# Rounding and splitting the attention queries in six pieces per pair of heads, with queries and keys in separate transfers

## The diff under test

The queries of a pair are rounded (ACT) and split (DVE) in six pieces of 256, 256 and 128 columns per head. Slot s handles the pieces that the group of slot s + 2 reads; the first head of the first pair is done before slot 0. The scores of every group wait for their own pieces, where before the first and third group of a pair waited for a whole head. A piece may be written once the group that read the same columns a pair ago has been scored. The transfer of a head's queries and keys becomes two, with semaphores of their own; the keys of a head are requested in the slots of before, its queries one slot later, and at the start the keys go first.

```diff
--- before.py
+++ after.py
@@ -44,6 +44,17 @@
     def evacs_to(s):
         return EVACS_PAIR * (s // 5) + FIRST_EVAC[s % 5] + (2 if s % 5 == 2 else 1)
+
+
+
+    Q_PIECES = ((0, 0, 256), (0, 256, 512), (0, 512, 640), (1, 512, 640), (1, 0, 256), (1, 256, 512))
+    Q_GROUP = (0, 1, 2, 2, 3, 4)
+    Q_LAST = (3, 6)
+
+    def q_pieces(s):
+
+        p, grp = divmod(s + 2, 5)
+        return [(p, i) for i, g in enumerate(Q_GROUP) if g == grp and p < PAIRS and not (p == 0 and i < 3)]
     def free_after(h):
@@ -181,7 +192,7 @@
         f_in, logged, summed, parted, cum_saved = (sem(n) for n in ("f_in", "logged", "summed", "parted", "cum_saved"))
         g_in = sem("g_in")
-        qk_in = [sem("qk_in_A"), sem("qk_in_B")]
+        q_in, k_in = [sem("q_in_A"), sem("q_in_B")], [sem("k_in_A"), sem("k_in_B")]
         v_in = sem("v_in")
         cum_in = [sem("cum_in_A"), sem("cum_in_B")]
         qa_ready, qb_ready = sem("qa_ready"), sem("qb_ready")
@@ -259,11 +270,15 @@
         @block.sync
         def _(sp):
-            def load_qk(h):
+            def load_q(h):
                 if h >= 2:
-                    sp.wait_ge(qb_ready, h - 1)
+                    sp.wait_ge(qb_ready, 6 * (h // 2 - 1) + Q_LAST[h % 2])
+                sp.dma_start(qk_raw[:, h % 2, 0:QW], qk[h, :, 0:QW]).then_inc(q_in[h % 2], 16)
+
+            def load_k(h):
+                if h >= 2:
                     sp.wait_ge(k_ready, h - 1)
-                sp.dma_start(qk_raw[:, h % 2, :], qk[h]).then_inc(qk_in[h % 2], 16)
+                sp.dma_start(qk_raw[:, h % 2, QW:QW + S], qk[h, :, QW:QW + S]).then_inc(k_in[h % 2], 16)
             def load_v(p):
                 if p >= 1:
@@ -298,7 +313,8 @@
             sp.dma_start(first[:, 2 * P:FT * P], w3t[0, :, 2 * P:FT * P]).then_inc(w3_in[0], 16)
             load_wout(1)
             load_wout(2)
-            load_qk(1)
+            load_k(1)
+            load_q(1)
             load_v(0)
             sp.wait_ge(padded, 4)
@@ -316,12 +332,14 @@
                     load_cum(2 * p + 1)
                     copy_k(2 * p + 1)
                 if grp == 0 and p + 1 < PAIRS:
-                    load_qk(2 * p + 2)
+                    load_k(2 * p + 2)
                     load_v(p + 1)
                 if s < FT - 2:
                     load_w3(s + 2)
                 if s == 2:
                     sp.dma_start(g_col[:, :], g).then_inc(g_in, 16)
+                if grp == 1 and p + 1 < PAIRS:
+                    load_q(2 * p + 2)
                 if s in (9, 10):
                     sp.wait_ge(cum_saved, 16)
@@ -329,10 +347,11 @@
                         sp.wait_ge(cum_in[h], 32)
                     load_w12(s - 9)
                 if grp == 2 and p + 1 < PAIRS:
-                    load_qk(2 * p + 3)
+                    load_k(2 * p + 3)
                 if grp == 3 and p + 1 < PAIRS:
                     load_cum(2 * p + 2)
                     copy_k(2 * p + 2)
+                    load_q(2 * p + 3)
                 if s in (12, 17, 22):
                     sp.wait_ge(w34_ps, {12: 4, 17: 6, 22: FT}[s])
@@ -366,7 +385,7 @@
                 side = h % 2
                 raw = qk_raw[:, side, QW:QW + S]
-                pool.wait_ge(qk_in[side], 16 * (h // 2 + 1))
+                pool.wait_ge(k_in[side], 16 * (h // 2 + 1))
                 if h >= 2:
                     pool.wait_ge(score_ps, free_after(h))
                 pool.tensor_copy(ka[:, side, :], raw).then_inc(k_hi, 1)
@@ -468,14 +487,13 @@
                 a, b = 2 * p, 2 * p + 1
                 if s in (0, 2):
                     pe.wait_ge(padded, 3 if s == 0 else 7)
+                pe.wait_ge(qb_ready, 6 * p + (1, 2, 4, 5, 6)[grp])
                 if grp == 0:
-                    pe.wait_ge(qb_ready, a + 1)
                     pe.wait_ge(k_ready, a + 1)
                     pe.wait_ge(cum_in[0], 16 * (p + 2))
                     if p >= 1:
                         pe.wait_ge(kb_in[0], 16 * p)
                 if grp == 2:
-                    pe.wait_ge(qb_ready, b + 1)
                     pe.wait_ge(k_ready, b + 1)
                     pe.wait_ge(cum_in[1], 16 * (p + 2))
                     if p >= 1:
@@ -684,12 +702,13 @@
         @block.scalar
         def _(act):
-            def head_q(h):
-
-                act.wait_ge(qk_in[h % 2], 16 * (h // 2 + 1))
-                if h >= 2:
-                    act.wait_ge(score_ps, free_after(h))
-                act.activation(qa[:, h % 2, 0:QW], qk_raw[:, h % 2, 0:QW], ACT.Copy, scale=-SCALE).then_inc(qa_ready, 1)
+            def q_piece(p, i):
+
+                side, c0, c1 = Q_PIECES[i]
+                act.wait_ge(q_in[side], 16 * (p + 1))
+                if p >= 1:
+                    act.wait_ge(score_ps, units_to(5 * (p - 1) + Q_GROUP[i]))
+                act.activation(qa[:, side, c0:c1], qk_raw[:, side, c0:c1], ACT.Copy, scale=-SCALE).then_inc(qa_ready, 1)
             def exp(s):
                 for i in range(len(UNITS[s % 5])):
@@ -800,13 +819,15 @@
                         gate_hi_part(GATE_STEP[n])
             act.dma_start(cum[:, 0, :], f).then_inc(f_in, 16)
-            act.dma_start(qk_raw[:, 0, :], qk[0]).then_inc(qk_in[0], 16)
+            act.dma_start(qk_raw[:, 0, QW:QW + S], qk[0, :, QW:QW + S]).then_inc(k_in[0], 16)
+            act.dma_start(qk_raw[:, 0, 0:QW], qk[0, :, 0:QW]).then_inc(q_in[0], 16)
             act.wait_ge(warm, 1)
             act.activation(row_inv[:, 0:1], row_sum[:, 0:1], ACT.Ln).then_inc(warm, 1)
             act.wait_ge(clipped, 2)
             act.activation(cum[:, 2, :], cum[:, 1, :], ACT.Ln).then_inc(logged, 1)
-            head_q(0)
+            for i in range(3):
+                q_piece(0, i)
             act.wait_ge(padded, 1)
             for part in range(2):
@@ -826,16 +847,12 @@
                     b_piece(m)
                 if 1 <= s <= GROUPS:
                     pT_hi_part(s - 1)
-                if s == 0:
-                    head_q(1)
                 if s <= B_SLOT:
                     weights(s)
                 for m in late:
                     b_piece(m)
-                if grp == 0 and 1 <= p < PAIRS:
-                    head_q(2 * p + 1)
-                if grp == 3 and p + 1 < PAIRS:
-                    head_q(2 * p + 2)
+                for p, i in q_pieces(s):
+                    q_piece(p, i)
                 if s == B_SLOT - 1:
                     xs_hi(0)
             copy_o(GROUPS - 1)
@@ -882,10 +899,11 @@
         @block.vector
         def _(dve):
-            def head_q_lo(h):
-                dve.wait_ge(qa_ready, h + 1)
-                dve.scalar_tensor_tensor(qb[0:64, h % 2, 0:QW], qk_raw[0:64, h % 2, 0:QW], -SCALE,
-                                         qa[0:64, h % 2, 0:QW].bitcast(F32), ALU.mult, ALU.subtract).then_inc(qb_ready, 1)
+            def q_lo_piece(p, i):
+                side, c0, c1 = Q_PIECES[i]
+                dve.wait_ge(qa_ready, 6 * p + i + 1)
+                dve.scalar_tensor_tensor(qb[0:64, side, c0:c1], qk_raw[0:64, side, c0:c1], -SCALE,
+                                         qa[0:64, side, c0:c1].bitcast(F32), ALU.mult, ALU.subtract).then_inc(qb_ready, 1)
             def bias_and_min(s):
@@ -1041,7 +1059,8 @@
             dve.wait_ge(parted, 1)
             dve.tensor_tensor(cum_parts[:, LO, :], cum[:, 0, :], cum_parts[:, HI, :].bitcast(F32),
                               ALU.subtract).then_inc(parted, 1)
-            head_q_lo(0)
+            for i in range(3):
+                q_lo_piece(0, i)
             pad(1)
             for s in range(SLOTS):
                 p, grp = divmod(s, 5)
@@ -1056,16 +1075,12 @@
                     invert_sums(s)
                 if 1 <= s <= GROUPS:
                     pT_lo_part(s - 1)
-                if s == 0:
-                    head_q_lo(1)
                 if s <= B_SLOT:
                     weights(s)
                 for m in late:
                     b_piece(m)
-                if grp == 0 and 1 <= p < PAIRS:
-                    head_q_lo(2 * p + 1)
-                if grp == 3 and p + 1 < PAIRS:
-                    head_q_lo(2 * p + 2)
+                for p, i in q_pieces(s):
+                    q_lo_piece(p, i)
                 if s == B_SLOT - 1:
                     xs_lo(0)
             add_o(GROUPS - 1)
```

## The program it belongs to

```python
scores = scale * np.matmul(q, k.transpose(0, 1, 3, 2))
cum = np.cumsum(np.log(np.clip(f, 0.0001, 1.0)), axis=-1)
scores = np.where(causal, -1e9, scores + cum[:, :, :, None] - cum[:, :, None, :])
scores = scores - np.max(scores, axis=-1, keepdims=True)
attn = np.exp(scores)
x = np.matmul(attn / (attn.sum(-1, keepdims=True) + 1e-09), v)   # heads side by side: 2304 x 512
h = ((x @ w1) * (x @ w2)) @ w3 @ w_out                           # first feed-forward stage
xn = h / np.sqrt(np.mean(h * h, -1, keepdims=True) + 1e-06) * rms_g
out = (silu(xn @ w_gate) * (xn @ w_val)) @ moe2_w_out            # second stage
```

## Where the time went without the edit

| | before |
|---|---|
| time, median of 3 runs | 994.32 us (992.89 to 994.57) |
| the profiled execution's own time | 992.57 us |
| its span | 990.8 us |
| PE matmul busy | 978.1 us, 99% of the span |
| PE weight loads busy | 910.1 us, 92% |
| DVE busy | 494.7 us, 50% |
| ACT busy | 418.3 us, 42% |
| POOL busy | 236.3 us, 24% |
| share of PE in the chain that ended last | 94% |

### Profiler output for the unedited kernel

How to read it: one execution, slowest core, us unless ns; L and a number is a source line. 1 busy time by engine, 2 the same in 40 slices (tenths; PEclk the granted TensorE clock), 3 DMA queues, 4 the chain that set the end, 5 groups by cost and what they waited for, 6 DMA issues and landing times.

```text
span 990.8 us, 17131 instructions
## 1 busy us (share of the span) xinstructions
PE 978.1 (99%) x6378; PEld 910.1 (92%) x6378; DVE 494.7 (50%) x1260; ACT 418.3 (42%) x1017; POOL 236.3 (24%) x312
## 2 busy tenths in 40 slices
PE   7999999999999999999999999999999999999998
PEld 3666899999999999999999999999999999999997
DVE  6788877777777777535567532112112112112211
ACT  4677766566666666434335433113112113112111
POOL 7568665344344434163000000000000000000000
PEclk9999999999999999999999999999999999999999
DMA  8533412222222220031022201001001001001001
GB/s 321 174 141 107 159 50 78 77 77 76 78 71 77 77 78 13 2 97 32 2 71 101 85 1 33 1 1 33 0 0 32 0 0 32 0 0 32 0 0 32
DMA packets 26379, 55.47 MB, mean 56 GB/s; under 512 B 2637, under 2 KB 11981, under 8 KB 26313
## 3 DMA queue, kind: packets, MB, share of 16 engines
q1 hardware_dynamic: 26056, 53.91, 16.7%
q10 hardware_dynamic: 256, 0.70, 0.2%
HBM read 45.30 MB, written 4.87 MB: 51 GB/s over the span
## 4 chain that ended last, share of the span: by engine, by line
PE 94%; DVE 2%; POOL 1%; DMA 1%; issue 1%; ACT 1%; SPq 0%; POOLq 0%; DVEq 0%; ACTq 0%
PE ps L648 30%; PE ps L581 20%; PE ps L658 15%; PE ps L596 10%; PE ps L511 4%; PE ps L560 4%; PE ps L497 4%; PE ps L536 3%; PE ps L527 2%; PE ps L489 2%; PE ps L541 1%; DVE xs L960 1%; DMA wout<-w_out 0%; PE ps L614 0%; POOL wtile L410 0%
## 5 line engine op out<-in xcount | busy, mean ns | idle before, releaser
L648 PE MATMUL ps<-xc,wtile 128*128 128x384 f32 x1728 | 311.1, 336 | 0.0
L648 PEld LDWEIGHTS ps<-xc,wtile 128*128 128x128 f32 x1728 | 301.6, 188 | 5.1
L581 PE MATMUL ps<-xs,wtile 128*128 128x256 f32 x1728 | 226.7, 283 | 0.1
L581 PEld LDWEIGHTS ps<-xs,wtile 128*128 128x128 f32 x1728 | 213.5, 189 | 1.6 <-DVE xs L960 0.3
L1080 DVE TENSOR_TENSOR prod_c<-ps,prod_c 128x384 f32<-128x384 f32 x72 | 40.2, 558 | 293.2 <-PE ps L648 293.2
L658 PE MATMUL ps<-wod,uc 128*128 128x512 f32 x648 | 160.6, 393 | 0.0
L658 PEld LDWEIGHTS ps<-wod,uc 128*128 128x128 f32 x648 | 120.5, 188 | 23.6 <-DVE uc L1083 1.3
L405 POOL TENSOR_SCALAR probs<-probs,row_inv 128x128 f32<-128x128 f32 (+2 forms) x144 | 81.4, 577 | 189.8 <-DVE row_inv L917 189.5
L596 PE MATMUL ps<-us,w 128*128 128x256 f32 x864 | 115.8, 283 | 0.9 <-DVE us L1014 0.9
L699 ACT ACTIVATE probs<-probs,row_min 128x128 f32<-128x128 f32 (+2 forms) x144 | 83.9, 583 | 67.8 <-DVE row_min L907 66.7
L851 ACT ACTIVATE prod_c<-ps 128x384 f32<-128x384 f32 x72 | 35.4, 492 | 180.4 <-PE ps L648 180.4
(11 more groups left out here) (82 smaller groups left out, 1033.0 us busy)
## 6 DMA issues: line engine op xcount, KB each, us to landing
qk_raw<-qk SPq DMA_DIRECT2D x31, 608.0 KB, 3.9
w_raw<-w_gv SPq DMA_DIRECT2D x12, 512.0 KB, 3.2
v_raw<-v_l SPq DMA_DIRECT2D x16, 320.0 KB, 4.3
out<-act_T SPq DMA_DIRECT2D x18, 256.0 KB, 2.7
kb<-ka SPq DMA_DIRECT2D x30, 144.0 KB, 2.3
w_raw<-w SPq DMA_DIRECT2D x8, 512.0 KB, 5.4
w3T<-w3t SPq DMA_DIRECT2D x7, 512.0 KB, 6.0
wo_raw<-wo SPq DMA_DIRECT2D x12, 256.0 KB, 2.7
```

Of the source, the lines that this page charges most:

```text
L581: mm = pe.matmul(ps[:, up_bank(n), j * CB:(j + 1) * CB], up_w(t, a, j, kt), xs[:, c % 2, b, kt, :], start=(kt == 0 and x == 0), stop=(kt = ...
L648: mm = pe.matmul(ps[:, slot + j, 0:CC], up_w(t, a, j, kt), xc[:, b, kt, :], start=(kt == 0 and x == 0), stop=(kt == KT - 1 and x == 2))
```

## A guess before measuring

The prediction took PE's own work to bound the kernel. Added DVE and ACT work off the path, a small possible gain and about 0.3 us start delay summed to -0.5 to +0.3 us of 994.32: 994.1 us, range 992.6 to 995.4.

## Measured

About level: a run takes 0.22% more time than it did.

| | before | changed |
|---|---|---|
| time, median of 20 runs | 993.56 us (992.30 to 995.37) | 995.39 us (993.63 to 997.75) |
| ratio to before (95% interval) | 1 | 1.0022 (1.0016 to 1.0028) |
| the profiled execution's own time | 992.57 us | 995.41 us |
| its span | 990.8 us | 993.6 us |
| PE matmul busy | 978.1 us | 979.3 us |

By the ratio the change is slower by 0.22%, about 2.2 us (993.56 x 0.0022); the two medians are 1.83 us apart.

A forecast was written before the change was run, and what follows sets the result against it.

The forecast's parts named there:

- the sum behind the range: Whole kernel: the forecast's terms together came to -0.5 to +0.3 us of 994.32 us.
- About 0.3 us more per head on DVE, some 10 us over 32 heads: Query split on DVE: three pieces take an estimated 1.1 us against one 0.85 us operation; by same overhead on ACT.
- Both have 9 us or more free in every 40 us, so this added work is off the path: Attention, DVE and ACT: some 10 us added on each over 32 heads fits in their free time, costing PE nothing.
- no row showed PE waiting for a query: Attention: profile rows list no PE wait for queries, given as support that the added work is off the path.
- The keys arrive earlier, but PE is held by w_out; the delay is about 0.3 us: Start: first head's split delays DVE's clearing of the second buffer about 0.3 us, behind which w_out's last quarter is requested.
- PE does bound the steady part: Steady attention: PE's own work is the bound, busy 40.00 of 40.00 us; DVE has 30.86, ACT 25.34.
- smoother bursts: Late weight product: smoother order returns at most PE's 0.6 and 0.4 us waits, part of that held by POOL's load.
- The strongest other way that was named: Stretch before 110 us: smoothing DVE and ACT bursts could bring some 3 us, to 991.3 us; faster by over 0.2%: 0.13.

## Review

### Why the prediction was wrong

The change made the kernel 0.22% slower (995.39 us against 993.56 us, ratio 1.0016 to 1.0028); the prediction was no change, with 994.1 us as the likeliest time and 995.4 us as the upper end. That 995.39 us still lies below that end is luck: the sum behind the range held no more than 0.3 us of loss.

**The main cause.** A piece that DVE begins behind a subtraction on POOL waits for its end, and what PE needs next stands behind the pieces in DVE's program order. In the traces PE reaches the same scores 2.70 us later than before, and this lag has two parts of about equal size, both by way of DVE.

At the start PE was 1.42 us behind. DVE ended the split of the first head 1.32 us later: 0.58 us because the queries, now requested behind the keys, were taken up 2.3 us later (ACT began on them at 8.25 us instead of 5.97 us), and 0.74 us because the three pieces took 1.55 us beside POOL's subtraction, where one operation had taken 0.81 us. The request for the last quarter of w_out, which waits for DVE's next operations, went out at 12.31 us instead of 10.98 us. Either of the two was enough to send the request late: with the queries second and the head split whole the request went out at 12.16 us; in another profile of the changed start the queries landed earlier, the pieces began on time, at 8.13 us, took 2.15 us, and the request went out at 12.34 us. With the queries requested first it went out at 10.46 us in one profile, where POOL still waited for its keys, the pieces took 0.94 us and the lag was -0.12 us, but at 12.61 us in another, where the keys came sooner and the pieces took 3.09 us.

Until 156 us another 1.28 us came. PE's next scores wait for a row minimum that stands behind two pieces on DVE, and at two places this added 0.44 and 0.62 us; the rest is the balance of waits for POOL and DVE that grew and others that shrank. With POOL's subtraction held until the pieces were done, and no work taken away, two pieces that had taken 1.57 us took 0.48 us, no wait for the row minimum was left, and the added lag was 0.14 us instead of 1.15 us.

With the separate transfers kept, the queries first and each head split in one operation, the kernel took 992.89 us, beside 992.81 us of the kernel before (1.0000, 0.9991 to 1.0009); with the queries second and each head in one operation, 993.84 us beside 992.98 us (0.9997 to 1.0015). The lags are of one profile each; that the pieces and the order of the first transfers together are the loss rests on these times, and how the loss is shared between them rests on the traces.

**"About 0.3 us more per head on DVE, some 10 us over 32 heads": mis-sized.** DVE's split went from 40.5 us to 59.3 us, 18.8 us more; on ACT the estimate held (23.4 to 34.4 us). The estimate took each piece at the time that an operation of its size takes alone, which holds (0.41 us for 256 columns, 0.26 to 0.31 us for 128). It left out waiting: in a run with one piece moved a slot earlier, a 128-column piece took 1.53 us when it began 0.02 us after a POOL subtraction of 1.42 us, and 0.31 us near the end of another. The trace before had it already: the whole 640-column operation took anything from 0.80 to 2.01 us, 1.27 us on average, where the prediction went by one of 0.85 us, and the longest began 0.09 us behind a POOL subtraction:

```profile
78.40 1.42 POOL L384 TENSOR_TENSOR ka<-qk_raw,ka 64x576 fp32r<-64x576 f32 x1
78.49 2.01 DVE L887 SCALAR_TENSOR_TENSOR qb<-qk_raw,qa 64x640 fp32r<-64x640 f32 x1
```

The Trainium skill says in "SBUF — State Buffer", sections "Who interferes with whom" and "Summary: rules for kernel authors", that a DVE instruction with two SBUF inputs contends with a GpSimd instruction that reads SBUF, and that the one that comes second blocks until the first is done; the 1.53 us piece agrees. By that rule each further piece is one more chance to come second.

**"Both have 9 us or more free in every 40 us, so this added work is off the path": the step that failed for the later part.** Where DVE had 30.86 of 40 us it was true: from 156 us on nothing was lost. Between 60 and 100 us the trace before has DVE busy for 34.11 of 40 us, so 5.9 us were free there and not 9 us, and it came to 36.13 us; and what counted was not its sum but its order: a row minimum that starts late holds PE's next scores. PE's new waits are for the row minimum (0.9 us) and for DVE's part of xs (0.7 us). That no row showed PE waiting for a query said nothing about what stands behind the queries on DVE.

**"The keys arrive earlier, but PE is held by w_out; the delay is about 0.3 us": the chain was right, its size was not.** The prediction named the way from DVE's split over the clearing of the second buffer to w_out, and took only the longer split into it. It did not ask when the queries land if they are requested second, nor what POOL does beside the pieces; the delay was 1.33 us at the request and 1.42 us at PE. Of DVE's 1.32 us nearly half, 0.61 us, was waiting: the three pieces took 1.55 us beside POOL's work on the keys, and 0.94 us when POOL had to wait for its keys.

**What held.** PE does bound the steady part, no gain came from smoother bursts, and the transfers in two parts cost nothing that the time shows once the queries go first and each head is split in one operation. The strongest other way that was named was a gain; a loss on DVE's order was not weighed.

### What to carry to other kernels

Before an elementwise operation is cut in pieces, look at the spread of its time, not at one row: here 0.80 to 2.01 us for the same work was the sign that it waits for another engine, and every piece can wait anew. Look also at what stands behind it in its engine's program order. And before a transfer at the start is cut in two, find out which half the first chain to the bounding engine needs, and request that one first. Here that alone was not safe: as long as the split stood in pieces, the half that landed second brought POOL's work beside them.

### What the runs showed of the hardware that was not expected

Of the two halves of the first head's transfer, requested 0.47 us apart on one queue while another queue was busy, the second was taken up 1.50 to 3.25 us after the first in six profiles, whichever it was. With the keys first POOL began at 5.27 us and ACT at 8.25 us in the changed kernel, and at 5.42 and 7.41 us in another run with the same start; with the queries first ACT began at 5.22 us and POOL at 8.47 us in one run, and at 5.49 and 6.99 us in another. In one transfer both began near 6 us (5.97 and 6.07 us).

PE's granted clock fell at the start in one profile, that of the run with POOL held back. There PE waited 3.70 us for the last quarter of w_out, until 17.14 us (15.15 us before); the stretches (PE busy, granted clock, DMA):

```profile
12.00:16.00 4.00, 1.45 (x7) 0.98 0.53 118
16.00:18.00 2.00, 0.86 (x1) 0.50 1.03 410
18.00:20.00 2.00, 2.00 (x5) 0.50 1.03 407
20.00:22.00 2.00, 2.00 (x6) 0.50 1.02 417
22.00:24.00 2.00, 2.00 (x5) 0.83 1.05 408
```

The clock was at the lower of its two levels, 1.2 GHz, when PE took up work again, and full again during the stretch from 22 us. By the scores that stand at 23.60 us before, the lag was 4.67 us, of which the later landing accounts for 1.99 us. In the run with a piece moved a slot earlier PE waited 2.60 us at the same place, the granted clock stayed at 1.00, and the lag was 1.46 us. So a wait of PE at the start can cost more than its own length.
